# Weight factors: parts side by side in SBUF, parts made earlier, first transfers one per slot

**Profiler page.** The page is one execution under the profiler, slowest core; times in us unless marked ns, Lnnn a source line. Parts: engine busy times, 40 slices in busy tenths (PEclk is TensorE's granted clock), DMA queues, the critical chain, the costliest instruction groups (busy, mean ns, idle before and its releaser), DMA issues.

```text
span 856.6 us, 14801 instructions
## 1 busy us (share of the span) xinstructions
PE 838.7 (98%) x5438; PEld 773.8 (90%) x5438; DVE 575.7 (67%) x1385; ACT 338.8 (40%) x841; POOL 174.0 (20%) x246
## 2 busy tenths in 40 slices
PE   5999999999999999998999999999999999999998
PEld 4999999999999999988899988888889898998897
DVE  6676566567666476666788767679666668665664
ACT  6565555455555344444446422124311114211111
POOL 4100000000000200622214333333323333233300
PEclk9999999999999999999999999999999999999999
DMA  7645357765354821998988986565955545655401
GB/s 259 221 136 162 94 198 255 260 233 174 123 168 125 281 88 56 279 298 243 275 251 217 242 242 164 144 147 118 263 115 120 121 112 142 169 121 123 111 13 73
DMA packets 109991, 148.56 MB, mean 173 GB/s; under 512 B 8416, under 2 KB 82656, under 8 KB 109920
## 3 DMA queue, kind: packets, MB, share of 16 engines
q1 hardware_dynamic: 48992, 88.89, 31.1%
q0 software_dynamic: 60928, 58.73, 30.1%
HBM read 107.23 MB, written 40.37 MB: 172 GB/s over the span
## 4 chain that ended last, share of the span: by engine, by line
PE 91%; DMA 3%; DVE 2%; ACT 2%; issue 1%; SPq 0%; DVEq 0%
PE hid L642 25%; PE acc L620 16%; PE hid L590 16%; PE acc L692 16%; PE bank_x L692 4%; PE bank_y L692 4%; PE acc L667 3%; DMA plain_mem<-in_w_in_b 3%; PE bank_x L722 2%; PE bank_x L713 2%; PE bank_x L671 1%; PE bank_y L671 1%; PE bank_x L771 1%; PE bank_y L771 1%; ACT plain_mem L971 1%
## 5 line engine op out<-in xcount | busy, mean ns | idle before, releaser
L573 POOL DMA_DIRECT2D split_mem<-factors_scratch x224 | 159.9, 714 | 627.7 <-DMA factors_scratch<-plain_mem 284.9
L642 PE MATMUL hid<-split_mem 128*128 128x384 f32 x1302 | 259.5, 337 | 4.9 <-DVE plain_mem L1308 4.7
L642 PEld LDWEIGHTS hid<-split_mem 128*128 128x128 f32 x1302 | 228.9, 189 | 22.5 <-issue 8.4
L1308 DVE TENSOR_TENSOR plain_mem<-hid,plain_mem 128x384 f32<-128x384 f32 x217 | 117.9, 552 | 94.0 <-PE hid L642 93.7
L944 ACT ACTIVATE split_mem<-plain_mem 128x384 fp32r<-128x384 f32 x128 | 67.3, 526 | 280.3 <-DVE plain_mem L1319 279.3
L692 PE MATMUL acc<-w_out,split_mem 128*128 128x512 f32 x576 | 148.3, 393 | 0.0
L590 PE MATMUL hid<-split_mem 128*128 128x384 f32 (+2 forms) x780 | 147.8, 338 | 0.0
L620 PE MATMUL acc<-split_mem,w_out 128*128 128x384 f32 x768 | 145.2, 337 | 0.8 <-DVE split_mem L1142 0.8
L590 PEld LDWEIGHTS hid<-split_mem 128*128 128x128 f32 x780 | 133.8, 189 | 2.7 <-issue 2.6
L620 PEld LDWEIGHTS acc<-split_mem,w_out 128*128 128x128 f32 x768 | 133.1, 188 | 2.2 <-DVE split_mem L1142 1.2
L692 PEld LDWEIGHTS acc<-w_out,split_mem 128*128 128x128 f32 x576 | 106.7, 188 | 16.9
(11 more groups left out here) (121 smaller groups left out, 837.7 us busy)
## 6 DMA issues: line engine op xcount, KB each, us to landing
split_mem<-factors_scratch POOLq DMA_DIRECT2D x224, 256.0 KB, 3.5
factors_scratch<-plain_mem SPq DMA_DIRECT2D x88, 256.0 KB, 2.9
plain_mem<-in_qk SPq DMA_DIRECT2D x15, 640.0 KB, 5.3
plain_mem<-in_v SPq DMA_DIRECT2D x18, 512.0 KB, 4.4
plain_mem<-in_w_in_a SPq DMA_DIRECT2D x24, 256.0 KB, 3.0
factors_scratch<-split_mem SPq DMA_DIRECT2D x24, 256.0 KB, 2.9
plain_mem<-x_scratch SPq DMA_DIRECT2D x8, 768.0 KB, 7.1
out<-plain_mem SPq DMA_DIRECT2D x18, 256.0 KB, 2.6
```

Of the source, the lines that this page charges most:

```text
L573: pool.dma_start(ring[k % 2][:, :, n, :], factors[(PER if w else 0) + c, PRODUCTS[n]].rearrange("p (w c) -> p w c", w=2)).then_inc(factor_ ...
L642: mm = pe.matmul(product_bank(k, n)[:, 0:TILE], ring[k % 2][:, wi, n, cc * 128:(cc + 1) * 128], xc[n][:, xi, cc * TILE:(cc + 1) * TILE], s ...
L1308: dve.tensor_tensor(to, product_bank(k, made_by)[:, 0:TILE], of, ALU.add).then_inc(summed, 1)
```

**Starting point.**

| what | value |
|---|---|
| time, median of 3 (range) | 856.78 us (854.81 to 857.04) |
| profiled execution, its own time | 858.36 us |
| its span | 856.6 us |
| PE busy | 838.7 us (98%) |
| DVE busy / ACT busy | 575.7 us / 338.8 us |
| mean DMA rate | 173 GB/s |
| plain tiles, 150 to 300 us: PE / DVE / ACT busy of 150 us, DMA share | 150.00 / 92.15 / 78.08, 0.59 |
| pair steps, 720 to 800 us: PE / DVE / ACT busy of 80 us, DMA share | 80.00 / 51.89 / 18.42, 0.58 |
| turn from plain to pairs, 390 to 400 us and 410 to 420 us: DMA share | 1.08 and 1.03 |

**Reference program.**

```python
# q, k, v: (4, 8, 576, 64)
scores = scale * (q @ k^T); kept where 0 <= i - j < 64; softmax; x = attn @ v
# 2304 tokens, d_model 512, d_ff 2048
h = x @ w_in_a;  x2 = (s * relu(h)**2 + b) @ w_out_a
h = x2 @ w_in_b; out = (max(h, 0) + alpha * min(h, 0)) @ w_out_b
```

**Patch.** A ring buffer holds, for each factor, its high and its low 256 columns next to each other, so that one casting transfer writes one run of 512 elements for each partition in place of two of 256. The matmuls read the same columns from the new places. Of the 88 parts, 58 are now made beside the plain tiles in place of 46: in twelve slots (every third from 17 to 50) two parts in place of one. The other 30 are made in the pair steps 1 to 6, five in each, in place of 42 at seven each. In the ACT and DVE programs the second part of a slot stands behind `copy_pt`. The seven casting transfers of pair step 0 are released by one plain slot each, in place of all by the first.

```diff
+    MADE_BEHIND = {-1: 0, 0: 0}
+    for c in range(C_A):
+        two = NF < c < NS * NF - 12 and c % 3 == 2
+        MADE_BEHIND[c + 1] = MADE_BEHIND[c] + (2 if two else 1 if NF < c < C_A - 1 else 0)
+    IN_SLOTS = MADE_BEHIND[C_A]
     def made_in_slot(c):
-        n = c - NF - 1
-        return range(n, n + 1) if 0 <= n < NI_A + 14 else range(0)
+        return range(MADE_BEHIND[c], MADE_BEHIND[c + 1])
...
+    MADE_BY = {n: IN_SLOTS for n in range(8)}
+    for n in range(7, 7 * NK):
+        MADE_BY[n + 1] = min(MADE_BY[n] + ((n % 7) not in (2, 5)), NI)
     def made_beside(k, q):
-        n = NI_A + 14 + 7 * (k - 1) + q - 1
-        return range(n, n + 1) if NI_A + 14 <= n < NI else range(0)
+        return range(MADE_BY[7 * k + q], MADE_BY[7 * k + q + 1])
...
-        ring = [halves(at, 7 * 256).rearrange("p w (n c) -> p w n c", n=7) for at in (0, 17408)]
+        ring = [split_mem[:, at:at + 3584].rearrange("p (n w c) -> p n w c", n=7, w=2) for at in (0, 17408)]
...
                 if k == 0:
-                    pool.wait_ge(up_done, C_A - NF + 1)
+                    pool.wait_ge(up_done, C_A - NF + 1 + n)
...
-                pool.dma_start(ring[k % 2][:, :, n, :], factors[(PER if w else 0) + c, PRODUCTS[n]].rearrange(
-                    "p (w c) -> p w c", w=2)).then_inc(factor_cast[k % 2][n], 16)
+                pool.dma_start(ring[k % 2][:, n].rearrange("p w c -> p (w c)"),
+                               factors[(PER if w else 0) + c, PRODUCTS[n]]).then_inc(factor_cast[k % 2][n], 16)
...
-                        mm = pe.matmul(product_bank(k, n)[:, 0:TILE], ring[k % 2][:, wi, n, cc * 128:(cc + 1) * 128],
+                        mm = pe.matmul(product_bank(k, n)[:, 0:TILE], ring[k % 2][:, n, wi, cc * 128:(cc + 1) * 128],
...
-                else:
+                if s - 2 in group_at:
+                    copy_pt(group_at[s - 2])
+                if s - 1 not in group_at:
                     for n in made_in_slot(s)[1:]:
                         made_high(n)
-                if s - 2 in group_at:
-                    copy_pt(group_at[s - 2])
```

More of the change, by code:

```diff
@@ L96, in made_at @@
     def made_at(n):
-        return n % 2 if n < NI_A + 14 else (n - NI_A - 14) % 4
+        return n % 2 if n < IN_SLOTS else (n - IN_SLOTS) % 4
     def made_in(n):
```

**Outcome.** Run time went down by 0.61%.

The kernel after takes 852.02 us (median of 6 runs, 851.5 to 853.15) against 857.08 us before (median of 6, 854.81 to 859.76). The ratio is 0.9939, 95% interval 0.9922 to 0.9955: faster by 0.6%. The profiled execution took 852.05 us with a span of 850.0 us.

What follows compares the result with a forecast made beforehand. The prediction took the matmul engine as the bound, busy 838.7 of 856.6 us. Of 4.7 us of waits and about 1.5 us at the lower clock it took 5 as won: 856.8 - 5 = 851.8 us, 8 in 10 between 847.5 and 857.0.

Steps and rivals of the forecast that it cites:

- What bounds the kernel: Whole kernel: the matmul engine is busy 838.7 of 856.6 us; only its idle time behind the start can be won.
- the term for matmuls that run slower: Pair steps: after a 2.39 us wait, twelve products took 3.86 us; about 1.5 us at the lower clock at stake.
- The cause of the waits: Pair steps: ACT stood 6.20 us for raw weights not landed; sums came late and PE waited, 4.7 us in all.
- the DMA engines' crowding: Pair steps: the DMA engines are full in just the stretch where raw weights land late; no separate size in us.
- the halved packets: Software queue: one run in place of two halves its packets, mean 1 KB; no separate gain in us.
- three reasons: Halved packets, two fewer parts a pair step, and first seven transfers not in a burst; 5 us won together.
- The sum: Pair steps: 4.7 us of waits and about 1.5 us at the lower clock at stake; 5 of 6.2 us won.
- "Shorter queues": Pair steps: two fewer parts a step leave ACT and DVE shorter queues and fewer raw loads; no separate size.
- The share of casting: DMA engines: casting falls from 30.1% to about 20%, by the hardware queue's rate of 88.89 MB for 31.1%.
- The cost in the plain tiles: Twelve plain slots: one more part costs some 0.4 us on ACT and 0.9 us on DVE each, nearly all hidden.
- The way to 863 us: Twelve plain slots: DVE waits 0.5 to 1 us each for raw loads, no pair-step gain; slower by over 0.3%: 0.12.

**Why the prediction was right, and where its reasons were wrong.**

The forecast was 851.8 us within 847.5 to 857.0; measured were 852.02 us.

**What bounds the kernel: right.** The forecast took the matmul engine as busy throughout, with only its waits after the turn from plain tiles to pairs to be won: 4.7 us of waits and about 1.5 us at the lower clock, of which 5 us would be. Its wait for emptied banks (for the sum that reads an earlier product out of its bank) fell from 4.7 to 1.6 us, the granted clock no longer fell below 1.00 from 380 to 420 us, and the medians lie 5.1 us apart. In the profiled executions, of which the one before lay 1.3 us above its median, the gain was 6.6 us. In the six pair steps that hold 6.4 of it, PE was idle 3.3 us less and busy 3.2 us less for the same 542 matmuls, so the term for matmuls that run slower was sized too low (1.5 us), and not all of the waits went.

**The cause of the waits: half right.** The forecast saw ACT stand 6.20 us before a made part, because the raw weights had not landed, and the sums behind it come late. That held. But it put the DMA engines' crowding first, and so the halved packets first among three reasons. The new layout alone took 858.92 us (ratio 1.0024, interval 1.0006 to 1.0043) and left ACT's waits for raw weights at 33.7 us, where they were 31.9; the slowest raw load landed after 10.0 us, where it was 9.4. The step that failed is that fewer and larger packets would let the raw loads land in time. The sum didn't divide its 5 us among the three reasons, and so it came out although the first of them was worth nothing. That much of it is luck.

**The main cause of the measured outcome is the pace at which parts are made in the pair steps.** With the new schedule of parts alone, the old layout and the old release, the kernel took 850.94 us (ratio 0.9932), with 1.8 us of such waits left. With the same 58 parts made early, but the other 30 at seven a step in place of five, it took 857.97 us (ratio 1.0019, interval 0.9997 to 1.0042), with 23.6 us of waits. There is one set of raw blocks, and each is loaded anew while the others are in use. Before, the last load of a weight group was issued at 390.37 us, ACT came for it 3.2 us later (its idle time began at 393.56), and it landed after 9.4 us: 6.2 us of waiting. That happened at the same place in steps 2, 3 and 4 (5.51, 6.20 and 5.86 us). ACT works in program order, so the copy of a sum that a later product needs stood behind it. With five parts a step, and the old layout, the like loads were issued at 381.51 and 403.30 us, ACT came for them 6.0 and 8.0 us later (387.46 and 411.33), and they landed after 4.1 and 6.8.

**How the pace does it: two ways that no run separates.** ACT came later (6.0 us in place of 3.2), and the load landed sooner (4.1 us in place of 9.4), as it no longer stood right behind the 768 KB load of the tokens. With a landing of 9.4 us, 6.0 us would not have been enough. The next load (403.30 us) did stand behind such a transfer; ACT came for it after it had landed, but DVE had been held by that same transfer (2.89 us), and ACT waits for DVE. In the kernel after, this raw load took 10.1 us, more than any in the kernel before, and ACT didn't wait for it; DVE had stood 5.65 us for the tokens. That pair step took as long after (18.7 us) as before (18.5); the two ahead of it took 15.6 us each in place of 18.8 and 19.0, and the gain lies there. The twelve parts made earlier are worth nothing by themselves that shows; that they are what makes a slow pace possible is argued, as no run tried a slower pace without them.

**"Shorter queues" for ACT and DVE: not shown as a reason.** The two parts fewer did make the queues shorter: over the same six pair steps DVE was busy for 68.2 us in place of 74.3, and ACT for 44.3 in place of 48.4. But before, in the step with the longest wait, DVE had 11.5 us of work and ACT 7.9, where a step without waits takes 15.6; both had room, and stood idle for weights. No run changed their load alone.

**The share of casting: mis-sized.** The forecast was about 20% of the engines, by the hardware queue's rate. Measured were 26.6% with everything, 25.5% with the layout alone, from 30.1%. A packet of 1 KB (mean 964 bytes) cost 30.1% x 16 x 856.6 us / 60,928 = 68 ns, one of 2 KB (mean 1,821 bytes) 26.6% x 16 x 850.0 us / 32,256 = 112 ns, so that 1.9 times the size costs 1.65 times as much. "DMA: Bandwidth & Descriptors" of the Trainium skill (Specifications) gives 512 bytes as the smallest transfer for line rate; both sizes lie above it, and the time agrees with that (no gain by the layout), though the engines' busy share did fall.

**Casting in the way: a part, of a size that is open.** With half of the bytes of the casting transfers left out in pair steps 2 to 6 of the kernel before, it took 854.35 us (ratio 0.9975, interval 0.9958 to 0.9992), and ACT still waited 29.4 us. The section on key constraints of "Trainium Kernel Development and Optimization" in the Trainium skill says that transfers of SyncE's and GpSimd's queues share the same 16 engines and interleave; the fall of the slowest raw load from 9.4 to 8.7 us agrees.

**The cost in the plain tiles: right.** The forecast had twelve slots with one more part nearly all hidden. PE's wait for the low half of an activation went from 0.8 to 1.3 us, and to 2.2 to 2.7 us in the three other kernels with these slots. The way to 863 us that the forecast feared, DVE waiting for a raw load in such a slot, didn't come about: from 20 to 370 us DVE has no wait for raw weights in the kernel after. What came in its place is that ACT waited 9.3 us in eight times for a part's buffer to be stored, and PE's waits there stayed at 1.3 us.

**What the forecast left out** is the load of the next pair's tokens. In the kernel after it took 8.5 us from issue to landing (7.7 before), DVE stood 5.65 us for it (3.2 before), and PE 1.58 us for the sum behind it; this is the one wait left for an emptied bank. The release of the first transfers one per slot gave 855.93 us alone (ratio 0.9979, interval 0.9963 to 0.9996), for a reason that is open, and added nothing that shows on top of the schedule: both together took 851.96 us.

**What to carry to other kernels.**

When an engine waits for a load, compare two times before looking at bandwidth: from the issue of the load (which follows the freeing of its buffer) to the buffer's next use, and from issue to landing. Here they were 3.2 and 9.4 us. Look too at what stands ahead of the load in its queue. Spreading the uses changed both and won all of the gain, while halving the number of packets won none and halving the casting bytes 0.25%. A reason that a profile suggests (engines full just there) is worth a run by itself when a change has several parts, since a right total can rest on the wrong part.

**What the runs showed of the hardware.**

A wait of 2.39 us of the matmul engine was followed by the lower clock: twelve matmuls took 3.86 us, where six take 1.20 at the full clock (2.4 GHz), and the granted clock was 0.50 (1.2 GHz) from 404 to 406 us. The kernel with the release alone showed the same after a wait of 2.16 us (twelve matmuls in 3.87 us); after the wait of 1.58 us in the kernel after, six took 1.28 us and the clock stayed at 1.00. The issue of a casting transfer on GpSimd took 537 ns with one run for each partition and 714 ns with two, and that was off the path: with the layout alone POOL was busy 41 us less (132.5 against 174.0), and the kernel's time did not fall.
